# Channel attention and two MLPs on one core: reordering ScalarE and VectorE work around TensorE's stream, and one queue for the first loads

## The edit

The first two rows of K and Q are both issued by SyncE (the second was ScalarE's). There are eight dummy products where there were seven. In steps 0 and 1 ScalarE takes the snapshot `snap2` ahead of rounding K11, and `snap1` of step 1 is moved into step 0, ahead of the ReLU of K21. In steps 41 to 47 and 51 VectorE adds K22 ahead of the low part of the weight forms; steps 2 to 5 keep their order there.

```diff
-    WARM = 7
+    WARM = 8
...
             load_rows(0, 0, 1, row_loaded[0])
+            load_rows(0, 1, 1, row_loaded[1])
...
-            act.dma_start(chunks[0][:, 1:2], token_rows(0, 1, 1)).then_inc(row_loaded[1], 16)
...
-                snap1(n)
+                if n != 1:
+                    snap1(n)
...
                 snap5(n)
-                round_g(n, K11)
-                snap2(n)
+                if n < 2:
+                    snap2(n)
+                    round_g(n, K11)
+                else:
+                    round_g(n, K11)
+                    snap2(n)
...
                     round_g(n, K22)
...
+                    if n == 0:
+                        snap1(1)
                     relu(n, K21)
...
-                if n in FORMS_AT:
+                if n in FORMS_AT and s == 0:
                     rest_forms(FORMS_AT[n])
-                elif s > 0 or g > 5:
+                elif n not in FORMS_AT and (s > 0 or g > 5):
                     for piece, j in x_pieces if s > 0 else x_pieces[:X_BEFORE]:
                         piece(s + 1, j)
                 add22(n)
                 if n in FORMS_AT and s > 0:
+                    rest_forms(FORMS_AT[n])
                     for piece, j in x_pieces:
                         piece(s + 1, j)
```

## What the kernel has to compute

```python
qn = q / (norm(q, axis=1) + 1e-6)
kn = k / (norm(k, axis=1) + 1e-6)
a = softmax(kn.transpose(0, 2, 1) @ qn / tau)
x = (v @ a).reshape(6080, 256)
h = x @ w_in1                               # 256 -> 2048
x = (maximum(h, 0) ** 2) @ w_out1           # 2048 -> 256
h = x @ w_in2
out = (h * clip(h + 3, 0, 6) / 6) @ w_out2
```

## The kernel as it stood

| | before |
|---|---|
| median of 3 runs | 1038.18 us (1038.07 to 1038.18) |
| profiled execution | 1037.63 us |
| its span | 1035.8 us |
| TensorE busy | 1031.3 us (100%) |
| VectorE busy | 787.2 us (76%) |
| ScalarE busy | 728.8 us (70%) |
| granted TensorE clock | 1.000 |
| chain that ended last | TensorE 97%, DMA 1%, VectorE 1% |

### One profiled run, no edit

How to read it: one execution, slowest core, us unless ns; L and a number is a source line. 1 busy time by engine, 2 the same in 40 slices (tenths; PEclk the granted TensorE clock), 3 DMA queues, 4 the chain that set the end, 5 groups by cost and what they waited for, 6 DMA issues and landing times.

```text
span 1035.8 us, 13683 instructions
## 1 busy us (share of the span) xinstructions
PE 1031.3 (100%) x4588; PEld 860.2 (83%) x4588; DVE 787.2 (76%) x1241; ACT 728.8 (70%) x1278; POOL 0.9 (0%) x8
## 2 busy tenths in 40 slices
PE   9999999999999999999999999999999999999998
PEld 8878888888888888888888888888888888888887
DVE  6999877667667667668888978877877877876765
ACT  6797887677677767667877757667757657666654
POOL 0000000000000000000000000000000000000000
PEclk9999999999999999999999999999999999999999
DMA  9810020110100101102131101001011010000101
GB/s 365 320 40 2 0 83 1 42 40 1 41 10 32 39 1 41 61 0 73 41 103 47 43 1 41 28 15 41 1 42 41 1 38 31 11 1 1 41 1 39
DMA packets 20774, 46.63 MB, mean 45 GB/s; under 512 B 1696, under 2 KB 10400, under 8 KB 20704
## 3 DMA queue, kind: packets, MB, share of 16 engines
q1 hardware_dynamic: 20416, 45.36, 12.2%
q10 hardware_dynamic: 288, 0.39, 0.1%
HBM read 33.29 MB, written 12.45 MB: 44 GB/s over the span
## 4 chain that ended last, share of the span: by engine, by line
PE 97%; DMA 1%; DVE 1%; ACT 0%; issue 0%; SPq 0%
PE sums L944 16%; PE sums L945 16%; PE sums L946 16%; PE bank_x L919 8%; PE bank_x L921 8%; PE bank_x L920 8%; PE sums L851 4%; PE bank_y L920 4%; PE bank_y L921 4%; PE bank_y L919 4%; PE bank_z L921 2%; PE bank_z L919 2%; PE bank_z L920 2%; DMA work<-w_in 0%; DMA early<-kq 0%
## 5 line engine op out<-in xcount | busy, mean ns | idle before, releaser
L702 DVE SCALAR_TENSOR_TENSOR g_lo<-work,g_hi 128x512 fp32r<-128x512 f32 (+1 forms) x384 | 261.4, 682 | 52.0 <-ACT g_hi L434 46.4
L945 PE MATMUL sums<-g_lo,wo_hi 128*128 128x512 f32 (+1 forms) x768 | 297.6, 387 | 0.0
L944 PE MATMUL sums<-g_hi,wo_hi 128*128 128x512 f32 (+1 forms) x768 | 297.5, 387 | 0.0
L946 PE MATMUL sums<-g_hi,wo_lo 128*128 128x512 f32 (+1 forms) x768 | 297.2, 387 | 0.0
L421 ACT ACTIVATE work<-work 128x512 f32<-128x512 f32 (+1 forms) x192 | 120.0, 625 | 226.5 <-DVE work L675 180.4
L434 ACT ACTIVATE g_hi<-work 128x512 fp32r<-128x512 f32 (+1 forms) x384 | 235.7, 625 | 23.8 <-DVE work L695 13.5
L946 PEld LDWEIGHTS sums<-g_hi,wo_lo 128*128 128x128 f32 x768 | 144.2, 188 | 28.7
L944 PEld LDWEIGHTS sums<-g_hi,wo_hi 128*128 128x128 f32 x768 | 144.2, 188 | 28.5 <-DVE g_lo L702 0.3
L945 PEld LDWEIGHTS sums<-g_lo,wo_hi 128*128 128x128 f32 x768 | 144.1, 188 | 28.0
L675 DVE TENSOR_TENSOR work<-bank_x,work 128x512 f32<-128x512 f32 (+1 forms) x96 | 65.2, 679 | 79.2 <-PE bank_x L921 45.1
L695 DVE SCALAR_TENSOR_TENSOR work<-work 128x512 f32<-128x512 f32 x144 | 98.1, 681 | 10.9 <-ACT work L421 2.1
(11 more groups left out here) (147 smaller groups left out, 1354.2 us busy)
## 6 DMA issues: line engine op xcount, KB each, us to landing
early<-kq SPq DMA_DIRECT2D x22, 512.0 KB, 12.9
work<-vT SPq DMA_DIRECT2D x5, 1024.0 KB, 5.2
yT<-work SPq DMA_DIRECT2D x10, 512.0 KB, 2.9
work<-yT SPq DMA_DIRECT2D x5, 1024.0 KB, 5.1
outT<-work SPq DMA_DIRECT2D x10, 512.0 KB, 2.6
work<-w_in SPq DMA_DIRECT2D x4, 512.0 KB, 14.1
early<-w_out SPq DMA_DIRECT2D x4, 512.0 KB, 11.6
work<-w_in SPq DMA_DIRECT2D x16, 128.0 KB, 2.7
```

The source lines that it names most:

```text
L702: nc.vector.scalar_tensor_tensor(out=g_lo[:, kk, 0:w], in0=gate_t[:, kk, 0:w], scalar=(1.0 if n < HALF_N else 1.0 / 6.0), in1=g_hi[:, kk, ...
L944: nc.tensor.matmul(out, w_hi, a_hi, start=first, stop=False)
L945: nc.tensor.matmul(out, w_hi, a_lo, start=False, stop=False)
L946: ins = nc.tensor.matmul(out, w_lo, a_hi, start=False, stop=final)
```

## Expected

TensorE was taken to bound the kernel, busy for 1031.3 of 1035.8 us. Gains of 0.2, 0.35, 0.5 and 0.1 us, 1.15 us in sum, led to a forecast of 1037.0 us, range 1036.2 to 1038.0.

## Timing with the edit

Change in run time: +0.12%.

The kernel became slower by a little: 1039.83 us (median of 22 runs, 1039.04 to 1040.74) against 1038.36 us (22 runs, 1037.92 to 1040.55), a ratio of 1.0012 with a 95% interval of 1.0007 to 1.0018. The forecast was 1037.0 us, with a range that ended at 1038.0.

The account below looks back on a forecast made before the run.

Parts of the forecast that it names:

- the start was counted as zero: Kernel start: the added dummy holds TensorE's input until about 4.32 us, hiding an earlier first row; gain counted as zero.
- 0.2 us in step 0: Step 0: the product waiting for the snapshot starts at 61.51 instead of about 61.40 and is slow to pick up; 0.2 us.
- 0.35 in step 1: Step 1: the product released by the snapshot at 67.33 could have started at 67.09; 0.24 plus 0.11 us of slow pick-up.
- 0.5 in step 47: Step 47: with the K22 sum ahead of the low part, the product behind it is ready in time; 0.5 us.
- its sibling steps: Steps 41 to 46: little loss like that of step 47 was seen; 0.1 us allowed.
- What moves back has more slack than that: ScalarE's roundings for later products, moved back by the reordering, have more slack than the about 0.6 us gained; no cost.
- The other side: Second and third loads land late, TensorE waits, shifted roundings in step 1 stall a product: 1040.5 us; slower by over 0.2%: 0.04.
- The 0.87 for a change within 0.2%: Whole kernel: chance 0.87 that the time changes by at most 0.2%, against 0.09 for faster and 0.04 for slower.

## Afterwards

### Why the prediction was wrong

**The main cause.** The load of the second row, moved behind the first on SyncE's queue, cost the time. With that move alone the kernel took 1039.59 us against 1038.42 (ratio 1.0013, 1.0004 to 1.0022); with everything else of the change and the load back on ScalarE's queue it took 1038.21 us (ratio 0.9999). The difference arises in the first 46 us: in all eight profiled executions the time, less the start of the first product behind the norms, is between 994.7 and 994.9 us. With the whole change that product started 2.93 us later.

**The step that failed: the start was counted as zero.** The prediction looked at the first score, where the added dummy was to hide an earlier landing, and at the second row, which it had TensorE need 0.87 us after the first (0.97 us in the trace of before). Both held: the scores began at 4.32 us with the whole change, and neither of the two rows was waited for behind that. It put no term in the sum for the loads behind them, the pair of rows and all that followed. That pair landed at 5.74 us before, at 6.65 us with the load alone and at 8.06 us in the trace of the whole change, where TensorE stopped 1.48 us for it. TensorE needed it by 6.15 us, so it had 0.4 us to spare.

**What was not seen at all: a second consumer.** The rows of K and Q also feed ScalarE's squares and VectorE's 25 sums of them. The sixth sum takes the last 64 tokens, a load of 128 KB that stands behind eight others in SyncE's line (behind nine after the change), and VectorE stood idle for it, for 2.10 us before and for 3.03 after. From that block on it had no pause longer than 0.27 us: in all eight traces the last sum starts 23.09 us behind it. So the landing of this load sets the end of the chain. The block came 3.26 us later with the whole change and 1.46 us later with the load alone, and so did the last sum. The late pair did not do that by itself: with the pair on ScalarE's queue the first sum started 1.13 us later than before, and the last one 0.12 us earlier. Before, TensorE came to the sums over the squares 0.7 us after VectorE had them (39.82 against 39.14 us); after, VectorE had them at 42.40 us, TensorE waited, and the softmax and all that follows moved with it. TensorE's own stop at the pair would have cost 2.06 us of lag without that. A trace of TensorE's waits alone does not show how thin that slack was, since nothing waited there before.

**What the reorderings won was sized well.** The forecast was 0.2 us in step 0, 0.35 in step 1 and 0.5 in step 47 with 0.1 for its sibling steps. The products started earlier by 0.18, 0.43 and 0.37 us.

**What they cost was not.** "What moves back has more slack than that" failed twice. In step 1 the snapshots ahead of the roundings delayed VectorE's next pieces by about 0.75 us, and the K22 sum of step 2 held TensorE for 0.41. In step 51 the K22 sum had to wait for TensorE anyway; the low part of the forms, which had filled a part of that time, came behind it, VectorE stood idle for 0.98 us instead of 0.42, the K12 sum came 0.45 us late, and TensorE lost that by step 52. From step 48 to step 52 it lost 0.58 us in all. With the reorderings alone the kernel took 1038.31 us against 1038.42 (ratio 1.0001, 0.9992 to 1.0010): about 1 us won and about 1 us lost.

**The other side was named but priced too low.** The prediction's contrary sentence had late second and third loads and a stall from the shifted roundings, for 1040.5 us. Late loads and such a stall both came about, at 1039.83 us, though the load that TensorE stopped for was the third and fourth row and not the second. The range ended at 1038.0 us and left this out. The 0.87 for a change within 0.2% came true by the size of the change alone: its sign was the other one.

**The dummy did nothing measurable**: with it alone, 1038.42 us against 1038.42.

**What stays open** is why the loads land so late, and how the loss divides in the usual execution: there is one trace of the whole change, slower than its median by 0.8 us, and one of the load alone, faster than its median by 0.7 us. In the latter TensorE did not stop for a load, and a slow start of its own (matmuls 0.43 us apart until 6.9 us) came to nearly the same lag as the late sums. The sum of the last 64 tokens also came 0.4 to 1.0 us later than before in the traces of four kernels that were not slower, against its 1.46 us.

Of the pair it is known that SyncE issues it 0.46 us later (its issues begin 0.45 to 0.47 us apart), but it landed 0.9 and 2.3 us later. It is not the single queue as such: with both rows as one load on SyncE's queue and none on ScalarE's the kernel took 1038.20 us against 1038.71, and the pair landed at 5.43 us. It was late only where it stood third in its line. In each of the three executions profiled with one queue there was also a stretch in which the transfers ran slower. The kernel before from 3.5 to 6.5 us (TensorE's busy time and matmuls, the granted clock, the share of the DMA engines, GB/s):

```profile
3.50:5.00 1.50, 1.28 (x6) 1.00 1.06 423
5.00:6.50 1.50, 1.50 (x9) 1.00 1.02 415
```

and the changed kernel:

```profile
3.50:5.00 1.50, 1.50 (x7) 1.00 0.83 284
5.00:6.50 1.50, 1.50 (x7) 1.00 1.03 284
```

From 5.0 to 6.5 us the load alone moved 347 GB/s and the one-load kernel 243, against 377 to 430 in the five executions with two queues. In the one-load kernel the slow stretch came when the pair had already landed, and it cost nothing that could be measured. Whether the second queue prevents that stretch, or three and five executions fell so by chance, no run here settles. The Trainium skill ("DMA: Bandwidth & Descriptors", section "Issuing engines are not separate DMA queues") says that transfers started by different engines run on the same 16 DMA engines and that starting them from several engines saves only the time of starting. The one-load kernel agrees, 1038.20 against 1038.71 us without a second queue. The move of the second row does not: 0.46 us of starting against 0.9 and 2.3 us of landing, and there the measurement decides.

### What to carry to other kernels

When a load is moved, follow every later load of the same line to everyone who reads it, and look above all for the last place where a chain stands idle for a load. What is late ahead of that place can be made up there; what is late at it passes through, and here a load of 128 KB that came 1.5 us late made the last of the sums 1.5 us late. Before a piece of work is put ahead of another, see whether that other piece would have waited there: work that fills such a wait is free as far as it does, and behind it costs its time again. Two rows that are needed together can be one load: that kept the first landing and the pair behind it in time with one queue.

### What the runs showed of the hardware that was not expected

How long TensorE's matmuls start at half their later rate differs from one execution to the next, also where the start of the program is the same. The scores started 0.43 us apart at first and 0.22 us apart later, the ratio of the clock's two levels, 1.2 and 2.4 GHz. The change came near 3.7, 4.1, 6.9, 6.9 and 10.3 us with seven dummies and near 5.2, 5.7 and 6.8 us with eight, where each trace has its first record of the granted clock. The 3.7 and 4.1 belong to two programs with the same start, and so do the 5.7 and 6.8. In the execution with 10.3 us TensorE had stood idle for 0.81 us between the dummies and a late first row, in the others for 0.33 us at most before that row. The column of the granted clock shows 1.00 in these stretches all the same, so here the spacing of the starts is what tells. In the profiled run with the eighth dummy alone this held the end of the start section back by about 1.1 us. In that with the pair on ScalarE's queue the end came 3.2 us later, 0.6 us of it by the late first row. That is as much as the whole change is worth or more, which is why single traces of this kernel lie up to 3 us apart and medians were needed.
